# Linear attention into two MoE layers on one core: loads of the head spread differently over two queues, first weight splits in halves, low halves of splits a step later

## The diff under test

In the head, all loads of k go on SyncE's queue and all of q on ScalarE's, with the first two loads of v behind q; the first half part of `w_in` moves from ScalarE's queue to SyncE's. The work lists of all engines in the head are put in another order, and two of four warm-up products become three shorter ones between the transposes. The first part of `w_out` is loaded and split in two halves. In layer one's first steps a weight's high part stands before `g_hi` and its low part before `g_lo`; part one of `w_in` is split at steps 0 and 1 in place of 1 and 2. On TensorE `q_transpose` follows `up`, and the first such `kv_product` follows `down_a`. In layer two the low parts of late weights and of tiles come a step after their high parts.

```diff
-        FIRST_HI = {1: ('in', 1), 2: ('out', 1), 4: ('in', 2), 6: ('out', 2), 8: ('in', 3), 10: ('out', 3)}
-        FIRST_LO = {2: ('in', 1), 3: ('out', 1), 5: ('in', 2), 8: ('out', 2), 9: ('in', 3), 12: ('out', 3)}
+        FIRST_HI = {0: ('in', 1), 1: ('out', 0), 2: ('out', 1), 4: ('in', 2), 6: ('out', 2), 8: ('in', 3), 10: ('out', 3)}
+        FIRST_LO = {1: ('in', 1), 2: ('out', 0), 3: ('out', 1), 5: ('in', 2), 8: ('out', 2), 9: ('in', 3), 12: ('out', 3)}
-        LATE_PARTS = {0: ('out', 2), 3: ('in', 3), 6: ('out', 3)}
+        LATE_HI = {0: ('out', 2), 3: ('in', 3), 6: ('out', 3)}
+        LATE_LO = {1: ('out', 2), 4: ('in', 3), 7: ('out', 3)}
...   SyncE, the head's loads
-            for p in range(0, NP, 2):
-                load_q0(sp, Unit(0, p))
-            for p in range(0, NP, 2):
+            for p in range(NP):
                 load_k0(sp, Unit(0, p))
-            for p in range(NP):
-                load_v0(Unit(0, p))
+            for p in range(2, NP):
+                load_v0(sp, Unit(0, p))
+            half = win_cols(0, 'first')
+            sp.dma_start(win_raw[:, :, half], w_in_d[0][:, :, half]).then_inc(win_first, 16)
             load_win(0, 0)
...
-            load_wout(0, 0)
+            half = wout_rows(0, 'first')
+            sp.dma_start(wout_raw[:, half, :], w_out_d[0][:, half, :]).then_inc(wout_first, 16)
             load_q(Unit(1, 0))
             load_k(Unit(1, 0))
             load_win(0, 1)
+            load_wout(0, 0)
             load_wout(0, 1)
...   ScalarE, the head
-            for p in range(1, NP, 2):
+            for p in range(NP):
                 load_q0(act, Unit(0, p))
-            for p in range(1, NP, 2):
-                load_k0(act, Unit(0, p))
-            half = win_cols(0, 'first')
-            act.dma_start(win_raw[:, :, half], w_in_d[0][:, :, half]).then_inc(win_first, 16)
+            for p in range(2):
+                load_v0(act, Unit(0, p))
             act.preload_act_table_set("natural_log_exp_and_others")
-            for p in range(NP - 1):
+            for p in range(NP):
                 q_exp(Unit(0, p))
-            k_exp0(Unit(0, 0))
-            q_exp(Unit(0, NP - 1))
-            k_exp0(Unit(0, 1))
-            k_back(Unit(0, 0))
-            k_exp0(Unit(0, 2))
-            k_exp0(Unit(0, 3))
-            k_back(Unit(0, 2))
+                k_exp0(Unit(0, p))
+            for p in range(2, NP):
+                k_back(Unit(0, p))
+            take_qT(Unit(0, 0))
+            take_qT(Unit(0, 1))
             win_hi_part(0, 'first')
-            for p in range(NP):
-                take_qT(Unit(0, p))
-                if p == NP - 1:
-                    x_hi(Unit(0, 0))
-            for p in range(1, NP):
-                x_hi(Unit(0, p))
+            x_hi(Unit(0, 0))
+            take_qT(Unit(0, 2))
...
             win_hi_part(0, 0)
-            wout_hi_part(0, 0)
+            wout_hi_part(0, 'first')
...   ScalarE, layer one's steps
                 relu(c, WIDTH[pos])
+                if pos == 0 and f in FIRST_HI:
+                    kind, i = FIRST_HI[f]
+                    hi_part(kind, 0, i)
                 g_hi(c, WIDTH[pos])
                 if unit_at(c):
                     q_exp(unit_at(c))
...
-                if pos == 0 and f in FIRST_HI:
-                    kind, i = FIRST_HI[f]
-                    hi_part(kind, 0, i)
...   VectorE, layer one's steps
                 square(c, w)
...
+                if pos == 0 and f in FIRST_LO:
+                    kind, part = FIRST_LO[f]
+                    lo_part(kind, 0, part)
                 g_lo(c, w)
...
-                if pos == 0 and f in FIRST_LO:
-                    kind, part = FIRST_LO[f]
-                    lo_part(kind, 0, part)
...   VectorE, layer two's steps
-                if c < END and split_at(pos, f) is not None:
-                    split_lo(pos + 1, split_at(pos, f))
+                if c < END and f and split_at(pos, f - 1) is not None:
+                    split_lo(pos + 1, split_at(pos, f - 1))
...   TensorE, the head
-            for p in range(NP):
+            for p in range(NP - 1):
                 k_transpose0(Unit(0, p))
-            for p in range(NP):
-                k_return0(Unit(0, p))
+                idle_product(TILE // 2)
+            k_return0(Unit(0, 0))
+            k_transpose0(Unit(0, 3))
+            k_return0(Unit(0, 1))
             kv_product(Unit(0, 0))
+            k_return0(Unit(0, 2))
             kv_product(Unit(0, 1))
+            k_return0(Unit(0, 3))
+            kv_product(Unit(0, 2))
             q_transpose(Unit(0, 0))
+            kv_product(Unit(0, 3))
             q_transpose(Unit(0, 1))
-            kv_product(Unit(0, 2))
-            kv_product(Unit(0, 3))
+            x_product(Unit(0, 0))
+            x_product(Unit(0, 1))
             q_transpose(Unit(0, 2))
-            x_product(Unit(0, 0))
+            x_product(Unit(0, 2))
             q_transpose(Unit(0, 3))
-            for p in range(1, NP):
-                x_product(Unit(0, p))
+            x_product(Unit(0, 3))
...   TensorE, layer one's steps
-                if n:
-                    q_transpose(n)
                 if c >= HA:
                     pe.wait_ge(ha_taken, c - HA + 1)
                 up(c, HA)
-                if n and n.has_kv:
-                    if n.fresh:
-                        pe.wait_ge(ones_ready, 1)
+                if n:
+                    q_transpose(n)
+                if n and n.has_kv and not n.fresh:
                     kv_product(n)
                 if c >= LAG_A:
                     down_a(c - LAG_A)
+                if n and n.fresh:
+                    pe.wait_ge(ones_ready, 1)
+                    kv_product(n)
```

More of the change, by code:

```diff
@@ L17 @@
 HA, HB = 2, 4
-WARM_UP = 4
+WARM_UP = 2
 EPS = 1e-9
@@ L186, in linear_attention_moe_kernel @@
         k_in, q_in, v_in = sem("k_in"), sem("q_in"), sem("v_in")
-        win_first = sem("win_first")
+        win_first, wout_first = sem("win_first"), sem("wout_first")
         win_in = [sem(f"win_in{i}") for i in range(NG)]
@@ L197, in linear_attention_moe_kernel, with chunks, wout_rows @@
         win_ready, wout_ready = sem("win_ready"), sem("wout_ready")
-        SPLIT_ORDER = [('in', 0, 'first')] + [(w, layer, i) for layer in range(2) for i in range(NG) for w in ('in', 'out')]
-        FIRST_HI = {1: ('in', 1), 2: ('out', 1), 4: ('in', 2), 6: ('out', 2), 8: ('in', 3), 10: ('out', 3)}
-        FIRST_LO = {2: ('in', 1), 3: ('out', 1), 5: ('in', 2), 8: ('out', 2), 9: ('in', 3), 12: ('out', 3)}
+        SPLIT_ORDER = ([('in', 0, 'first'), ('in', 0, 0), ('out', 0, 'first'), ('in', 0, 1), ('out', 0, 0), ('out', 0, 1)] +
+                       [(w, 0, i) for i in range(2, NG) for w in ('in', 'out')] +
+                       [(w, 1, i) for i in range(NG) for w in ('in', 'out')])
+        FIRST_HI = {0: ('in', 1), 1: ('out', 0), 2: ('out', 1), 4: ('in', 2), 6: ('out', 2), 8: ('in', 3), 10: ('out', 3)}
+        FIRST_LO = {1: ('in', 1), 2: ('out', 0), 3: ('out', 1), 5: ('in', 2), 8: ('out', 2), 9: ('in', 3), 12: ('out', 3)}
         NEXT_HI = {6: ('in', 0), 9: ('out', 0), 10: ('in', 1), 13: ('out', 1), 14: ('in', 2)}
         NEXT_LO = {7: ('in', 0), 10: ('out', 0), 11: ('in', 1), 14: ('out', 1), 15: ('in', 2)}
-        LATE_PARTS = {0: ('out', 2), 3: ('in', 3), 6: ('out', 3)}
+        LATE_HI = {0: ('out', 2), 3: ('in', 3), 6: ('out', 3)}
+        LATE_LO = {1: ('out', 2), 4: ('in', 3), 7: ('out', 3)}
+        def chunks(layer, i):
+            if i == 'first':
+                return 0, GF // 2
+            return GF // 2 if (layer, i) == (0, 0) else GF * i, GF * (i + 1)
         def win_cols(layer, i):
-            if i == 'first':
-                return slice(0, GF // 2 * P)
-            return slice((GF // 2 if (layer, i) == (0, 0) else GF * i) * P, GF * (i + 1) * P)
+            return slice(chunks(layer, i)[0] * P, chunks(layer, i)[1] * P)
+        def wout_rows(layer, i):
+            return slice(*chunks(layer, i))
         kT_done, kneg_done, kexpT_done = sem("kT_done"), sem("kneg_done"), sem("kexpT_done")
@@ L267, in load_k0, with load_v0 @@
                 engine.dma_start(k0_raw[0:SP, n.p, :, h, :], k_u[n.u, :, h]).then_inc(k_in0[n.p], 16)
+        def load_v0(engine, n):
+            engine.dma_start(n.v, v_u[n.u]).then_inc(v_in0[n.p], 16)
         @block.sync
@@ L283, in load_k @@
                     sp.dma_start(n.kh[:, h], k_u[n.u, :, h]).then_inc(k_in, 16)
-            def load_v0(n):
-                sp.dma_start(n.v, v_u[n.u]).then_inc(v_in0[n.p], 16)
             def load_v(n):
@@ L295, in load_win @@
                     sp.wait_ge(h_ready, FC * (TILES - 1) + GF * (i + 1))
-                f0, f1 = (GF // 2 if (layer, i) == (0, 0) else GF * i), GF * (i + 1)
-                sp.dma_start(win_raw[:, :, f0 * P:f1 * P],
-                             w_in_d[layer][:, :, f0 * P:f1 * P]).then_inc(win_in[i], 16)
+                cols = win_cols(layer, i)
```

(132 more changed lines are left out.)

## What the kernel has to compute

```python
# attention; q, k, v are (4, 8, 576, 64)
q_s = np.exp(q - q.max(-1, keepdims=True)); q_s = q_s / (q_s.sum(-1, keepdims=True) + 1e-9)
k_s = np.exp(k - k.max(2, keepdims=True));  k_s = k_s / (k_s.sum(2, keepdims=True) + 1e-9)
x = einsum('bhsd,bhde->bhse', q_s, einsum('bhsd,bhse->bhde', k_s, v))   # then x as (2304, 512)
# layer one: w_in1 (512, 2048), w_out1 (2048, 512)
x = (s * np.maximum(x @ w_in1, 0) ** 2 + b) @ w_out1
# layer two
h = x @ w_in2
out = (h * np.tanh(softplus(h))) @ w_out2
```

## The kernel as it stood

| | us |
|---|---|
| median of 3 runs (lowest, highest) | 867.39 (866.69, 869.55) |
| the profiled execution | 865.46 |
| its span | 863.7 |
| TensorE (PE) busy in it | 844.2 (98%) |
| VectorE (DVE) busy | 578.7 (67%) |
| ScalarE (ACT) busy | 371.4 (43%) |

### One profiled run, no edit

The page is one execution under the profiler, slowest core; times in us unless marked ns, Lnnn a source line. Parts: engine busy times, 40 slices in busy tenths (PEclk is TensorE's granted clock), DMA queues, the critical chain, the costliest instruction groups (busy, mean ns, idle before and its releaser), DMA issues.

```text
span 863.7 us, 10853 instructions
## 1 busy us (share of the span) xinstructions
PE 844.2 (98%) x4320; PEld 700.6 (81%) x4320; DVE 578.7 (67%) x992; ACT 371.4 (43%) x619; POOL 18.1 (2%) x29
## 2 busy tenths in 40 slices
PE   7899999999999999999999999999999999999998
PEld 5678878888888889988888778897788888888886
DVE  6777756453555446433557878978978887888775
ACT  4645333232332234333445444655544454445442
POOL 4000000000000000000000000000000000000000
PEclk9999999999999999999999999999999999999999
DMA  9911211111111000012221000100000010001001
GB/s 265 322 41 41 52 27 40 41 41 34 34 35 34 14 13 13 13 46 95 94 96 61 1 1 0 50 1 1 25 1 0 1 49 1 0 1 49 1 0 50
DMA packets 62466, 36.35 MB, mean 42 GB/s; under 512 B 49360, under 2 KB 52688, under 8 KB 62416
## 3 DMA queue, kind: packets, MB, share of 16 engines
q1 hardware_dynamic: 58976, 34.02, 13.8%
q10 hardware_dynamic: 3440, 1.64, 0.8%
HBM read 30.93 MB, written 4.72 MB: 41 GB/s over the span
## 4 chain that ended last, share of the span: by engine, by line
PE 86%; DVE 7%; ACT 4%; issue 1%; DMA 1%; ACTq 0%
PE banks L884 40%; PE banks L900 22%; PE banks L919 20%; PE banks L865 2%; PE banks L846 2%; DVE t L764 1%; ACT t L529 1%; DVE g L787 1%; DMA k_raw<-in_k_dram 1%; PE banks L855 1%; DVE t L759 1%; ACT wout_hi L433 1%; ACT t L531 1%; DVE wout_lo L684 1%; DVE t L754 1%
## 5 line engine op out<-in xcount | busy, mean ns | idle before, releaser
L884 PE MATMUL banks<-xhi,win_hi 128*128 128x512 f32 (+1 forms) x640 | 242.6, 379 | 5.3 <-DVE win_lo L684 3.8
L884 PE MATMUL banks<-xhi,win_lo 128*128 128x512 f32 (+1 forms) x640 | 236.2, 369 | 0.0
L884 PE MATMUL banks<-xlo,win_hi 128*128 128x512 f32 (+1 forms) x640 | 236.1, 369 | 0.0
L919 PE MATMUL banks<-wout_hi,g 128*128 128x512 f32 x576 | 190.6, 390 | 4.7 <-DVE g L787 3.8
L900 PE MATMUL banks<-g,wout_hi 128*128 128x512 f32 (+1 forms) x640 | 182.9, 370 | 0.0
L884 PEld LDWEIGHTS banks<-xhi,win_hi 128*128 128x128 f32 x640 | 120.9, 189 | 27.7 <-issue 5.0
L660 DVE SCALAR_TENSOR_TENSOR g_raw<-g_raw,s_col 128x512 f32<-128x512 f32 (+1 forms) x80 | 55.8, 698 | 127.7 <-ACT g_raw L451 127.7
L884 PEld LDWEIGHTS banks<-xlo,win_hi 128*128 128x128 f32 x640 | 121.1, 189 | 21.8 <-issue 1.0
L884 PEld LDWEIGHTS banks<-xhi,win_lo 128*128 128x128 f32 x640 | 120.9, 189 | 20.6
L900 PEld LDWEIGHTS banks<-g,wout_hi 128*128 128x128 f32 x640 | 115.1, 189 | 20.1
L919 PEld LDWEIGHTS banks<-wout_hi,g 128*128 128x128 f32 x576 | 108.2, 188 | 28.5 <-DVE g L787 6.3
(11 more groups left out here) (77 smaller groups left out, 717.3 us busy)
## 6 DMA issues: line engine op xcount, KB each, us to landing
wout_raw<-in_moe_w_out_dram SPq DMA_DIRECT2D x8, 1024.0 KB, 7.0
win_raw<-in_moe_w_in_dram SPq DMA_DIRECT2D x7, 1024.0 KB, 6.7
out_dram<-xy SPq DMA_DIRECT2D x18, 256.0 KB, 2.6
kbuf<-in_k_dram SPq DMA_DIRECT2D x24, 144.0 KB, 3.1
g_flat<-in_v_dram SPq DMA_DIRECT2D x24, 144.0 KB, 3.2
g_flat<-in_v_dram SPq DMA_DIRECT2D x4, 288.0 KB, 8.6
qbuf<-in_q_dram SPq DMA_DIRECT2D x8, 112.0 KB, 3.4
qbuf<-in_q_dram SPq DMA_DIRECT2D x8, 96.0 KB, 2.5
```

Source lines behind the costliest of these rows:

```text
L884: last = nc.tensor.matmul(Hb[c % ring][:, 0:w], a[:, i, cols], m, start=(i == 0 and n == 0), stop=(i == KC - 1 and n == XPASS - 1))
L919: last = nc.tensor.matmul(Y[i][:, :], g[:, slot(c), a, rows], m[:, f, :], start=(f == 0 and n == 0), stop=(f == FC - 1 and n == XPASS - 1))
```

## Forecast, written ahead of the run

The prediction took TensorE as the limit from the first up product at 24.45 us to the end; gains of 5 + 2.5 + 1 = 8.5 us turn 867.4 into 858.9 us, range 855.5 to 863.0.

## Timing with the edit

The edit saved 1.0% of the run time.

The changed kernel takes 858.68 us (median of 4 runs, 857.40 to 858.95) where the kernel before takes 867.32 (median of 4 runs); the ratio is 0.9897 with a 95% interval of 0.9877 to 0.9917. The profiled execution took 858.65 us, its span 856.9 us, 6.8 less than the span before. (The profiled execution of before, 865.46 us, was a short one of its kernel, so the spans differ by less than the medians.)

What follows compares the result with a forecast made beforehand.

Steps and rivals of the forecast that it cites:

- 5 us gained at step 4 of the first tile: Layer one, first tile: splitting part one of `w_in` a step earlier recovers 5 of 6.9 us lost to waits and slow clock.
- 2.5 gained in the head: Before the first up product: k alone on its queue packs TensorE, ScalarE and VectorE closer, gaining 2.5 us.
- 1 at the turn to layer two: Low parts a step later keep VectorE from waiting on ScalarE, gaining 1 of the 2.3 us TensorE misses there.
- 1.7 us for a relu that would come late: Step 2's relu comes late behind the q exponential, leaving about 1.7 us of wait, too short to lower the clock.
- the last k landing up to a microsecond earlier: Head: with the same total of loads, the last k lands at most a microsecond before the earlier 11.82 us.
- The prediction's way to the other side: Splits wait for loads, relus come late, TensorE idles at steps 3 to 5, head gains nothing: 867 us; within 0.3%: 0.10.

## Review

### Why the predicted time was right and one step of it wrong

The prediction said 858.9 us and the kernel took 858.68, but the sum came out by cancellation, which is luck. It had three terms: 5 us gained at step 4 of the first tile, 2.5 gained in the head, 1 at the turn to layer two. Measured from trace to trace these are 7.1 gained, 8.1 lost and 2.9 gained, and 4.9 us came in places for which the prediction had no term.

**The main cause of the gain is that weight splits no longer stand between two engines' step work.** Before step 4 TensorE had waited 1.17 us and 3.84 us, and then ran twelve products in 4.58 us in place of 2.72, most of them at a granted clock of 0.50, its lower level of 1.2 GHz: 6.9 us. This stretch gained 7.1 of the 14.9 us won behind the head. In the changed kernel ScalarE splits part one of `w_in` at step 0 and VectorE at step 1, ahead of the next unit's softmax work, and no wait is left. With these splits alone put back the kernel took 866.83 us in place of 858.68, with a wait of 5.93 us for the same low part. The prediction named this mechanism and sized it at 5, because it left 1.7 us for a relu that would come late. That relu ran at 45.21 to 45.79 us and the up product that needs its bank started at 46.61: it had 0.8 us to spare.

The Trainium skill (TensorE: Matmul & The Clock Gate, Wait — 56ns, not 53.3ns?) gives 426.7 ns from start to start of 512-column matmuls at 1.2 GHz and 215.7 ns at 2.4 GHz. The trace agrees for the lower level: before, step 4's products started 0.42 to 0.43 us apart. At the higher level they started 0.22 to 0.23 us apart here (twelve in 2.72 us, 227 ns each), some 11 ns more than the page's figure.

**The low halves a step later were the second cause, and undersized.** The prediction counted 1 of 2.3 missing us at the turn to layer two. There 2.9 us were gained, and 3.2 more where the following tiles are split inside layer two. The stretch it had read, 480 to 520 us, could not show those. With both halves back in one step the kernel took 863.52 us, 4.8 more, and exactly the old waits returned: 3.8 us in four for g's low part and 0.9 for a copied bank. In these traces a wait cost TensorE more than its length in the list: the six waits behind step 4 in the kernel before come to 6.1 us (1.42, 0.74, 1.59, 0.36, 1.10, 0.87), while the stretches that hold them gave back 7.9 us (1.85, 2.93, 3.16). What the rest consists of is not shown.

The 1.85 us between step 5 and the second tile were not foreseen either. The kernel before waits 1.42 us at 124.60 us for the next tile's last low part of x. The change puts that subtraction at the head of VectorE's step, and the wait is gone. That this edit removed it is read from the traces, it was not run alone.

**The step that failed is the gain of 2.5 us in the head, "With k alone on its queue, each unit's transposes, returns and products can follow its own data".** The head became 8.1 us longer (first up product at 32.56 us, before 24.45). With the old head put back whole, the kernel took 852.75 us, 5.9 less than as changed. (The 8.1 us are against one execution of the kernel before that was 1.9 us shorter than its median; from the medians the loss is some 6.3 us, an estimate.) The head of the change was thus a loss, and the gains behind it do not depend on it: from the first up product to the end five kernels with the same steps and different heads took 824.1 to 824.3 us, and the kernel before 839.2.

The head lost in two ways. The old loads alone brought the first up product back to 29.62 us (855.80 us in all, 2.9 less), the old work lists alone to 29.41 (854.96, 3.7 less). At the same granted clock, 1.00 all through the head, the old head ended at 24.45 us, new lists with old loads at 29.62, and new lists with new loads at 31.65: the lists cost the more. Alone on one queue, k's packets of some 250 bytes moved 0.88 MB between 2 and 12 us while q and v on the other moved 1.61 MB in packets of some 1,090. The prediction had assumed that an equal total of loads means an equal arrival of the last k. It had the last k landing up to a microsecond earlier, while SyncE could hand over the last load of k only at 11.95 us, later than all of k had landed before (11.82). The second unit's k, whose first load was handed over by 2.8 us, landed only at 12.57. As to the lists, leaving the idle products between the transposes out, with four warm-up products again, won 1.6 us of the 3.7 that the new lists cost with the old loads. The rest is put down to order, as the chain of waits shows it and no run does alone: VectorE takes the maxima of q behind those of k (before, all four of q were done by 7.0 us), and the last units go to ScalarE and back one at a time.

The prediction's way to the other side, loads that hold up splits and relus behind them, did not come about: no step behind the head waited in the changed kernel, nor with the old head, 6.6 us earlier.

What is left open: how much of each part of the head's loss is the granted clock, which differed from trace to trace, and how the order part divides among single entries of the lists.

### What to carry to other kernels

Where two engines each do half of a conversion in lists that they run in order, put the second half a step behind the first and both ahead of work that can wait; here a step's delay without any change in work was worth 4.8 us, and the place of the first splits 8.2. Before giving a load a queue of its own, look at how large its pieces are and what the other queue carries at the same time: here the queue with the small ones moved 0.88 MB and the other 1.61. And where a change has several parts, lay the traces over each other at the borders of stages first: a net gain of 8.6 us held a loss of 6 that could be left out.

### What was not expected of the hardware

The granted clock fell in different places of one and the same head. Between the changed kernel, the one with the splits back and the one with the late low parts back nothing differs before step 0 but where one part of `w_out` is loaded and split. The first had its clock at 0.50 from 12 to 18 us, the second had a mean of 0.58 from 22 to 30 us, the third 1.00 throughout, and the first up product came at 32.56, 34.92 and 31.65 us.

```profile
12.00:18.00 6.00, 5.39 (x24) 4.74 (x25) 2.70 (x5) 2.69 (x7) 2.04 (x2) 0.50 1.04 257
```

```profile
22.00:30.00 8.00, 8.00 (x83) 6.12 (x80) 2.49 (x10) 2.94 (x4) 2.92 (x4) 0.58 0.96 251
```

```profile
10.00:20.00 10.00, 7.81 (x64) 6.67 (x64) 5.58 (x10) 4.44 (x12) 3.08 (x3) 1.00 1.07 244
20.00:30.00 10.00, 7.99 (x98) 5.50 (x99) 6.13 (x16) 5.29 (x9) 4.12 (x5) 1.00 1.10 322
```

Two waits for k stood ahead of it each time (together 5.7, 5.3 and 4.6 us). In the second, from the third unit's kv product (23.22 us) to the first up product took 11.70 us, in the third (22.96 us) 8.69: 3.0 us with the lower clock there. In the first, where the clock was low early on, the stretch from the second unit's k transposes to the first kv product took 6.48 us against 6.10 in the third: there it cost 0.4 at most, and the rest of its lateness is k landing later. So the same head in one trace can be 3 us longer by the clock alone, and its length should be read with its clock column. The two kernels with the old loads and the new lists, with and without the idle products, were both at 1.00 all through the head, so the 1.6 us between them is free of this.
